# Work moved from VectorE and GpSimd to ScalarE in a fused attention and two-layer MLP kernel

### What does this kernel compute?

```python
for t in range(S):                       # attention: B, H, S, D = 4, 8, 768, 48
    ar, ai = a_re_n[:, :, t, :, None], a_im_n[:, :, t, :, None]   # a scaled so that |a| <= 0.999
    S_re, S_im = ar * S_re - ai * S_im + k_t v_t, ar * S_im + ai * S_re
    y[:, :, t] = einsum('bhd,bhde->bhe', q[:, :, t], S_re)
x = y as (3072, 384)
for e in range(4):                       # MoE, F = 1024 for each expert
    out += p[:, e:e + 1] * (np.maximum(x @ w1[e], 0.0) @ w2[e])
h = out @ w_in                           # second MLP, F = 2048
result = np.maximum(0.01 * h, h) @ w_out
```

### What does the change do?

The leaky ReLU of the second MLP is now two ScalarE Prelu activations that read the same PSUM tile, one rounded into the high part and one kept in full. The DVE maximum and the ACT copy of its result are gone. The score blocks of levels 6 and 7 are written into A by ScalarE copies, two and one of them, each of one square block (32 or 64 partitions). The negated plane of each level of T is a ScalarE copy with scale -1; it used to be a GpSimd subtraction. The GpSimd products of a level wait for it. The low part of y (the `xt` subtraction) is after p0 and r0 of the next chunk, one slot later. At tree level 6, the Q work of a batch's first chunk and the K work of its last chunk, whose results nothing reads, is left out. The loop of phases is written out.

```diff
@@ -37,12 +37,13 @@
 
 PE_AT = {0: ["s0", "s1"], 3: ["s2"], 4: ["s3"], 6: ["s4"], 7: ["s5"], 9: ["s6"], 10: ["s7"],
          12: ["t"], 13: ["y"], 14: ["u"]}
-ACT_AT = {0: ["k1"], 1: ["n1"], 2: ["x3", "n2"], 4: ["k2", "x4"], 5: ["k3", "x5"], 6: ["x6"], 7: ["k4"],
-          8: ["x7", "k5"], 10: ["k6"], 12: ["t"], 13: ["+k0", "y", "+x1"], 14: ["+v"], 15: ["s", "+x2"]}
+ACT_AT = {0: ["k1"], 1: ["n1"], 2: ["x3", "n2"], 4: ["k2", "x4"], 5: ["k3", "x5"], 6: ["x6"], 7: ["+g0", "k4"],
+          8: ["+g1", "x7", "k5"], 9: ["+g2"], 10: ["+g3", "+g4", "m6", "k6"], 11: ["+g5", "+g6", "+g7", "m7"], 12: ["t"], 13: ["+k0", "+x1"], 14: ["y", "+v"],
+          15: ["s", "+x2"]}
 DVE_AT = {0: ["p1", "q1", "m0"], 1: ["r1", "a1", "m1"], 2: ["p2", "r2"], 3: ["q2", "m2", "n1"],
           4: ["a2", "p3", "q3", "n2"], 5: ["m3", "r3", "a3", "p4", "q4"], 6: ["n3", "m4", "n4", "r4"],
-          7: ["a4", "p5", "q5", "m5"], 8: ["r5", "a5", "p6", "q6"], 9: ["m6", "r6"], 10: ["a6", "m7"],
-          12: ["+q"], 13: ["y"], 14: ["+p0", "+r0", "+q0"], 15: ["s"]}
+          7: ["a4", "p5", "q5", "m5"], 8: ["r5", "a5", "p6", "q6"], 9: ["r6"], 10: ["a6"],
+          12: ["+q"], 13: ["+p0", "+r0"], 14: ["y", "+q0"], 15: ["s"]}
 POOL_AT = {2: ["a"], 4: ["b"], 5: ["+d"], 6: ["c"], 7: ["t0"], 8: ["t1"], 9: ["t2", "t3"], 10: ["t4", "t5", "t6"], 14: ["+z"]}
 
...
@@ -194,15 +196,11 @@
 
             return not (isinstance(G, int) and G == 0)
 
-        def phases(eng, phase):
+        def phases(phase):
 
             phase((0, 0), None)
-            phase((0, 1), (0, 0))
-            with eng.Fori(0, B - 2) as b:
-                phase((b + 1, 0), (b, 1))
-                phase((b + 1, 1), (b + 1, 0))
-            phase((B - 1, 0), (B - 2, 1))
-            phase((B - 1, 1), (B - 1, 0))
+            for g in range(NBLK - 1):
+                phase(((g + 1) // 2, (g + 1) % 2), (g // 2, g % 2))
             phase(None, (B - 1, 1))
 
...
@@ -210,7 +208,7 @@
             n = n_of(b, c)
             par = c % 2
             ar, ai = (ins[:, par, i].rearrange("p a b -> p (a b)") for i in (2, 3))
-            i = n * 9
+            i = n * 8
             if step == "a":
                 eng.wait_ge(n_act, n * 4 + 2)
                 eng.tensor_tensor(n_sq[:], n_mag[:], n_err[:], ALU.add).then_inc(n_pool, 1)
@@ -231,9 +229,6 @@
                 eng.wait_ge(s_rdy, floor((n - 1) * 2))
                 eng.tensor_tensor(T[0][:, par, 0], ar, n_num[:], ALU.mult).then_inc(n_pool, 1)
                 eng.tensor_tensor(T[0][:, par, 2], ai, n_num[:], ALU.mult).then_inc(n_pool, 1)
-                eng.wait_ge(n_pool, i + 8)
-                eng.tensor_tensor(T[0][:, par, 1], zero[:].broadcast_to([P, WIDTH]), T[0][:, par, 2],
-                                   ALU.subtract).then_inc(n_pool, 1)
 
         block = ctx.enter_context(nc.Block())
...
@@ -376,19 +371,18 @@
 
                 n = n_of(b, c)
                 J = WIDTH >> (l + 1)
-                i = n * 28 + 4 * l
+                i = n * 21 + 3 * l
                 Tl = T[l][:, c % 2].rearrange("p s (j two) -> p s j two", two=2)
                 Tn = T[l + 1][:, c % 2]
                 second = Tl[:, 0::2, :, 1]
                 u1, u2 = (x[:, :, 0:J] for x in (pt1, pt2))
-                pool.wait_ge(n_pool, n * 9 + 9)
+                pool.wait_ge(n_pool, n * 8 + 8)
+                pool.wait_ge(t_neg, n * (LV + 1) + l + 1)
                 pool.wait_ge(t_step, floor(i))
                 pool.tensor_tensor(u1, second, Tl[:, 0:1, :, 0].broadcast_to([P, 2, J]), ALU.mult).then_inc(t_step, 1)
                 pool.tensor_tensor(u2, second[:, ::-1], Tl[:, 1:3, :, 0], ALU.mult).then_inc(t_step, 1)
                 pool.wait_ge(t_step, i + 2)
                 pool.tensor_tensor(Tn[:, 0::2], u1, u2, ALU.add).then_inc(t_step, 1)
-                pool.wait_ge(t_step, i + 3)
-                pool.tensor_tensor(Tn[:, 1], zero[:].broadcast_to([P, J]), Tn[:, 2], ALU.subtract).then_inc(t_step, 1)
 
...
@@ -448,14 +442,24 @@
                 ar, ai = (ins[:, c % 2, i].rearrange("p a b -> p (a b)") for i in (2, 3))
                 if step == 1:
                     act.wait_ge(in_ld[c % 2], landed(b, c))
-                    act.wait_ge(n_pool, floor(n * 9))
+                    act.wait_ge(n_pool, floor(n * 8))
                     act.activation(n_mag[:], ar, ACT.Square).then_inc(n_act, 1)
                     act.activation(n_err[:], ai, ACT.Square).then_inc(n_act, 1)
                 else:
-                    act.wait_ge(n_pool, n * 9 + 1)
+                    act.wait_ge(n_pool, n * 8 + 1)
                     act.activation(n_mag[:], n_sq[:], ACT.Sqrt).then_inc(n_act, 1)
                     act.wait_ge(n_act, n * 4 + 3)
                     act.activation(n_err[:], n_mag[:], ACT.Square).then_inc(n_act, 1)
+
+            def negate(b, c, l):
+
+                n = n_of(b, c)
+                if l:
+                    act.wait_ge(t_step, n * 21 + 3 * l)
+                else:
+                    act.wait_ge(n_pool, n * 8 + 8)
+                act.wait_ge(s_rdy, floor((n - 1) * 2))
+                act.activation(T[l][:, c % 2, 1], T[l][:, c % 2, 2], ACT.Copy, scale=-1.0).then_inc(t_neg, 1)
 
             def expand(n, c, s):
...
@@ -486,7 +490,23 @@
                 if l == 1:
                     act.wait_ge(k_zero, n + 1)
                 act.wait_ge(sc_done, floor(n * 8 + (l + 1 if l > 1 else 0)))
+                if l == LV - 1 and c[1] == CB - 1:
+                    act.sem_inc(k_cpd, 1)
+                    return
                 act.activation(half(K[:, l % 2], m, 1), half(K[:, (l - 1) % 2], m, 1), ACT.Copy).then_inc(k_cpd, 1)
+
+            def merge(n, s):
+
+                act.wait_ge(sc_done, n * 8 + s + 1)
+                act.wait_ge(y_done, floor(n))
+                act.wait_ge(zeroed, 1)
+                act.wait_ge(masked, n * 6 + 6)
+                m = 1 << (s - 1)
+                src = sc[:, s % 2].rearrange("p (h t) -> p h t", h=H)
+                for j in range(64 // m):
+                    at = 2 * m * j
+                    act.activation(A[at:at + m, :, at + m:at + 2 * m], src[at:at + m, :, j * m:(j + 1) * m],
+                                   ACT.Copy).then_inc(merged, 1)
 
             def attend(b, c, what):
...
@@ -546,19 +570,15 @@
                             act.activation(hid[:, j % RH, 0], hps[:, j % 2, 0:TB], ACT.Relu).then_inc(h_act, 1)
                         else:
                             act.wait_ge(h_lo, G * SL + j - RG + 1)
-                            act.activation(act_t[:, (j - J1) % RG], hps[:, j % 2, 0:TB], ACT.Copy, scale=0.01)\
+                            act.activation(hid[:, j % RH, 0], hps[:, j % 2, 0:TB], ACT.Prelu, alpha=0.01)\
+                                .then_inc(h_leak, 1)
+                            act.activation(act_t[:, (j - J1) % RG], hps[:, j % 2, 0:TB], ACT.Prelu, alpha=0.01)\
                                 .then_inc(h_act, 1)
-                        if j > J1:
-                            gate_hi(G, j - 1)
-                        elif j == 0 and has_before(G):
-                            gate_hi(G - 1, SL - 1)
                     if att:
                         for what in ACT_AT.get(j % SLC, []):
                             attend(att[0], att[1] * CT + j // SLC, what)
                     if piece_at(moe, j) is not None:
                         split_high(piece_at(moe, j))
-                if att is None:
-                    gate_hi(G, SL - 1)
 
             def split_high(j):
 
@@ -567,21 +587,18 @@
                     act.wait_ge(w_st[j % 2], j // 2 * 16)
                 act.activation(w_split[:, j % 2, :, 0], w_raw[:, j % RW], ACT.Copy).then_inc(w_hi, 1)
 
-            def gate_hi(G, j):
-                act.wait_ge(h_gate, G * J2 + j - J1 + 3)
-                act.activation(hid[:, j % RH, 0], act_t[:, (j - J1) % RG], ACT.Copy).then_inc(h_hi, 1)
-
             norm(0, 0, 1)
             norm(0, 0, 2)
+            for l in range(LV + 1):
+                negate(0, 0, l)
             act.wait_ge(zeroed, 1)
             for what in ("k0", "x1", "v", "x2"):
                 attend(0, 0, what)
-            phases(act, phase)
+            phases(phase)
 
 
         @block.vector
         def _(dve):
-            dve.sem_inc(h_gate, 2)
             dve.sem_inc(o_free, 3)
             for half_ in range(2):
...
@@ -646,9 +663,12 @@
             def products_q(n, b, c, l):
                 m, J, Tl, tmp, re, im = level(c, l)
                 if l:
-                    dve.wait_ge(t_step, n * 28 + 4 * l)
+                    dve.wait_ge(t_neg, n * (LV + 1) + l + 1)
                 q = half(Q[:, c % 2], m, 1)
                 dve.wait_ge(q_rdy, n * 8 + l + 1)
+                if l == LV - 1 and c == 0:
+                    dve.sem_inc(q_prod, 2)
+                    return
                 if l < 2:
...
@@ -799,10 +829,10 @@
                     G = moe[0] * 2 + moe[1]
                     probabilities(G)
```

(79 more changed lines are left out.)

### Where does the old version spend its time?

One profiled execution on the slowest core, in us unless ns is written; L12 is line 12 of the kernel. 1 busy time (PEld: TensorE's weight loads), 2 busy tenths in 40 slices (PEclk: granted clock), 3 DMA queues, 4 the chain that ended last, 5 costly groups with the idle time before them and its releaser, 6 DMA issues.

```text
span 2126.1 us, 33413 instructions
## 1 busy us (share of the span) xinstructions
PE 1790.9 (84%) x11112; PEld 1751.4 (82%) x11112; DVE 1668.3 (78%) x2139; ACT 704.2 (33%) x1314; POOL 898.1 (42%) x999
## 2 busy tenths in 40 slices
PE   1444579888899899898899798898998898999999
PEld 1444579878899798888899798898898898899999
DVE  8998897788886987967976987968977887966223
ACT  2233334243233342333332442333332342323112
POOL 6875764635523524515514435416425335320000
PEclk9566699899999999999999999999999999999999
DMA  2665489775664564554664555654655555545876
GB/s 60 174 200 158 141 272 320 246 237 185 187 197 139 162 202 155 175 166 147 188 193 147 164 185 158 182 168 150 203 182 155 167 176 167 167 159 182 265 223 219
DMA packets 154675, 389.28 MB, mean 183 GB/s; under 512 B 17024, under 2 KB 47744, under 8 KB 152192
## 3 DMA queue, kind: packets, MB, share of 16 engines
q1 hardware_dynamic: 154496, 387.04, 58.2%
HBM read 344.51 MB, written 42.47 MB: 182 GB/s over the span
## 4 chain that ended last, share of the span: by engine, by line
PE 42%; DVE 39%; issue 16%; ACT 1%; DVEq 1%; POOL 1%; DMA 0%; ACTq 0%; SPq 0%; POOLq 0%
PE ops L995 16%; PE hps L981 15%; DVE pk L674 7%; DVE pq L654 6%; DVE pq L655 6%; PE yps L937 5%; DVE pk L673 4%; DVE A L700 3%; PE sc L897 2%; DVE K L686 2%; DVE hid L848 2%; DVE Q L680 2%; PE sc L950 1%; DVE hid L852 1%; PE sc L912 1%
## 5 line engine op out<-in xcount | busy, mean ns | idle before, releaser
L995 PE MATMUL ops<-wb,hid 128*128 128x384 f32 x3456 | 682.4, 342 | 34.6 <-DVE hid L852 33.8
L995 PEld LDWEIGHTS ops<-wb,hid 128*128 128x128 f32 x3456 | 598.8, 190 | 42.0 <-DVE hid L852 26.3
L981 PE MATMUL hps<-xt,wa 128*128 128x384 f32 x2304 | 467.6, 348 | 99.0 <-DVE hid L848 97.3
L981 PEld LDWEIGHTS hps<-xt,wa 128*128 128x128 f32 x2304 | 419.7, 196 | 112.8 <-DVE hid L848 57.3
L897 PE MATMUL sc<-qx,K 128*128 128x128 f32 x2304 | 322.2, 300 | 103.4 <-DVE K L686 98.8
L897 PEld LDWEIGHTS sc<-qx,K 128*128 128x128 f32 x2304 | 317.3, 216 | 109.4 <-issue 88.8
L546 ACT ACTIVATE hid<-hps 128x384 fp32r<-128x384 f32 x256 | 125.8, 492 | 667.4 <-PE hps L981 665.6
L470 ACT ACTIVATE qx<-Q 64x512 f32<-64x512 f32 (+1 forms) x336 | 202.6, 603 | 251.4 <-DVE Q L680 229.3
L981 PE MATMUL hps<-x2t,wa 128*128 128x384 f32 x1152 | 227.3, 344 | 30.9 <-DVE act_t L824 25.3
L981 PEld LDWEIGHTS hps<-x2t,wa 128*128 128x128 f32 x1152 | 205.3, 193 | 40.5 <-DVE act_t L824 18.9
L848 DVE SCALAR_TENSOR_TENSOR hid<-hps,hid 128x384 fp32r<-128x384 f32 x256 | 139.7, 546 | 117.5 <-ACT hid L546 117.4
(11 more groups left out here) (95 smaller groups left out, 2132.3 us busy)
## 6 DMA issues: line engine op xcount, KB each, us to landing
wa<-split SPq DMA_DIRECT2D x384, 384.0 KB, 3.3
wb<-split SPq DMA_DIRECT2D x384, 384.0 KB, 4.0
split<-w_split SPq DMA_DIRECT2D x48, 768.0 KB, 4.2
ins<-heads_in SPq DMA_DIRECT2D x48, 384.0 KB, 7.6
w_raw<-w SPq DMA_DIRECT2D x64, 192.0 KB, 4.4
vd<-values SPq DMA_DIRECT2D x24, 192.0 KB, 3.7
out<-acc SPq DMA_DIRECT2D x8, 576.0 KB, 3.4
w_raw<-w_in SPq DMA_DIRECT2D x16, 192.0 KB, 4.7
```

Of the source, the lines that this page charges most:

```text
L981: mm = pe.matmul(hps[:, j % 2, 0:TB], w[:, a, k], x[:, c, k], start=(k + a + c == 0), stop=(k == KT_ - 1 and a == 1))
L995: mm = pe.matmul(ops[:, t, 0:DM], hid[:, j % RH, a, t * C:(t + 1) * C], wb[:, j % RB, c], start=first and a + c == 0, stop=last and a == 1)
```

### How fast was the old version?

| | |
|---|---|
| median of 3 runs | 2130.54 us (2129.3 to 2132.79) |
| span of the profiled execution | 2126.1 us |
| busy PE, PEld | 1790.9 us (84%), 1751.4 us (82%) |
| busy DVE | 1668.3 us (78%) |
| busy ACT | 704.2 us (33%), x1314 |
| busy POOL | 898.1 us (42%), x999 |
| chain that ended last, by engine | PE 42%, DVE 39%, issue 16%, ACT 1%, POOL 1% |
| first 300 us | PE busy 136.39, DVE 271.41, POOL 205.31 us |
| 300 to 1960 us (attention and MLP together) | PE busy 1493.7 of 1660 us, granted clock 0.95 to 0.99 |
| 1960 us to the end (MLP alone) | PE busy 160.80 of 166 us, DVE 48.51 us |
| ACT table loads | 2, 1.3 us each |
| POOL negations of T at 128x512, x256, x128, x64 | 31.5, 22.6, 13.2, 10.2 us in 24 chunks |
| DVE Q products and sum at one level | 1038, 1018 and 952 ns |
| DVE K products and sum at one level | 861, 1267 and 1154 ns |

### What did the forecast say?

The prediction took PE and DVE to bound the kernel together. From 2130 us it took 72 us of gain (some 60 between 300 and 1960 us, 12 before) and added 10 us: 2068 us, 2025 to 2115 us in 8 cases of 10.

### What happened to the run time?

Change in run time: +0.44%.

The kernel after takes 2138.52 us (median of 6 runs, 2137.27 to 2143.19) against 2131.03 us of before in the same comparison: a ratio of 1.0044, 95% interval 1.003 to 1.0058. It is slower by 0.4%, where 2068 us was forecast.

The account below looks back on a forecast made before the run.

Parts of the forecast that it names:

- its term for this hand-over between ScalarE and GpSimd: In-order ScalarE waits for GpSimd's tree in five slots of each chunk, delaying relus and Q and K copies: 10 us lost.
- the start: The DVE-bound first 300 us: 12 us were to be gained there.
- about 170 us less to do: DVE over the whole kernel: 138 us of work shed plus 30 to 40 us less slowing by GpSimd.
- 60 us of it would come back: Between 300 and 1960 us: 40% of PE's 166 us of idle time, some 60 us, gained.
- 70 counted: Leaky ReLU of the second MLP: DVE sheds 128 maxima, 70.4 us.
- 43 counted: Score blocks of levels 6 and 7: DVE sheds 48 of 168 predicated copies at 0.89 us, 43 us.
- 30 to 40 counted: DVE work slowed beside GpSimd: 30 to 40 us saved as the GpSimd negations go.
- 40% of PE's idle time: Between 300 and 1960 us PE idles 166 us; 40% of it, some 60 us, was taken as gain.
- counted little: xt subtraction moved behind p0 and r0: idles DVE less than 174 us, but PE mostly works then; little gain.
- some 90 us of GpSimd negations: GpSimd's negations of T, some 90 us, go; 30 to 40 us of slowed DVE work counted for them.
- the case in which it stalls every chunk: ScalarE-GpSimd hand-over stalls 1 us in five slots of 23 chunks: 115 us, time about 2175 us; slower had chance 0.12.

### Why was the prediction wrong?

The change made the kernel slower by 0.4% (2131.0 to 2138.5 us), and the main cause is one position in ScalarE's order. The copy of a chunk's last score block stood behind the last negations of the next chunk's decay tree. Each negation waits for a GpSimd product, PE's K transposes wait for the copy, and MLP matmuls stand behind the transposes. With that copy alone moved ahead of three negations the kernel took 2077.9 us: 60.6 us less, for the same work on every engine. The sum of the prediction failed at its term for this hand-over between ScalarE and GpSimd, 10 us, and second at the start, from which it expected 12 us and which came 25 us later.

*What bounds the kernel, and what DVE sheds.* The prediction said that PE and DVE bound it together, that DVE would have about 170 us less to do, and that 60 us of it would come back between 300 and 1960 us. DVE shed less, 116 us: alone, the two Prelus took 45 us off its busy time (70 counted), the score copies 22 (43 counted) and the negations 26 (30 to 40 counted). But the gain was there: with the negations left on GpSimd the kernel took 2078.9 us, 50 us below before of the same comparison, and with them on ScalarE in a better order 2069.4. The sum did not fail for want of a gain. That 2069.4 lies beside the forecast of 2068 is chance: against before, that kernel's third chunk was ready 14 us later, where 12 us were to be won, and from there to the last chunk it took 67 us less, where 60 were counted.

*Which DVE work was worth something.* The prediction priced all of it alike, at 40% of PE's idle time, and that was wrong in its parts. The Prelu alone gave 33 us (2095.4 us) for 45 us of DVE work: PE had waited for these results 45 times, 59.1 us in all, and these waits went, though its waits for DVE's K grew by 35 us. The score copies alone gave nothing (2129.5 us) for 22 us off DVE's busy time: PE's waits stayed as they were, 13.8 us where it had waited 15.5 us for the last copy. The later xt subtraction, of which the prediction "counted little", gave 8 us (2078.9 against 2087.2 with the negations on GpSimd), and DVE's idle time in front of it fell from 178 to 162 us. The left-out level-6 work was not run alone; how much of the rest is its share stays open.

*Contention with GpSimd.* "30 to 40 us of slowed DVE work" go with the negations: alone, their move took 26 us off DVE's busy time, and 5 us off the kernel (2123.5 us, ratio 0.9975). Behind these 5 us stand 18 us lost by the time the third chunk was ready and 19 us won from there to the last. (It counted some 90 us of GpSimd negations; before, they took 101.) The mechanism was right and the size somewhat too high; how much of the 19 us is DVE's shorter work and how much GpSimd's shorter tree was not run apart. The Trainium skill, SBUF — State Buffer, Who interferes with whom, states that a DVE instruction with two SBUF inputs contends with a GpSimd instruction that reads SBUF. The trace agrees: the same product took 0.68 us beside an idle GpSimd and 1.78 us beside a GpSimd product.

*The hand-over between ScalarE and GpSimd: the step that failed.* The prediction named it, took 10 us for it, and gave the case in which it stalls every chunk 115 us. It reasoned about what a held ScalarE delays (relus, Q and K copies) and not about which single step stands last behind the chain and who waits for that one. The last score copy was the step with PE right behind it. PE waited 74.4 us for score copies, 28.3 us once the last one stood first. Of the 60.5 us between the two profiled executions 54 lie between the third and the last chunk; behind the first 300 us the waits for score copies went from 41.2 to 1.9 us. 18 us were not even waits but the same matmuls at a lower granted clock (0.926 against 0.937 over the whole). The waits for ScalarE's K copies, as large in the kernel after (69.0 us), were not the loss: they were 68.5 us once the one copy had moved. Giving the copies back to DVE had the same effect (2066.5 us). And behind the start the negations alone cost nothing, where the copy was still DVE's: neither part was bad there, and only both together were.

*The start.* The prediction expected 12 us from the DVE-bound first 300 us; instead the third chunk was ready 25 us later. There ScalarE's K copies, weight splits and expanded Q (the copy of Q that the score matmuls read) stood behind negations, and PE's first score matmul on expanded Q began at 42.4 us against 34.9. Six of the first eight negations behind it gave 7 us (2131.4 us). With the score copies first, moving the K copies of slots 7 and 8 and the first expanded Q ahead of negations as well gave nothing more (2069.6 against 2069.4 us): in the first 300 us PE's 47.0 us of waiting for ScalarE's K became 36.8 us more for DVE's K, the third chunk was ready 6 us earlier, and the rest took 6 us longer. With the negations of the first four chunks on GpSimd, and the others on ScalarE with the copies first, the kernel took 2048.4 us, 21 us below the same order with all on ScalarE. Its third chunk was ready 20 us earlier, and here the later phases had not absorbed the late start. Of the versions that were run it is the fastest, 3.8% below before.

The written-out loop changed nothing (0.9998), and no table load was added for Prelu: ScalarE had two in the whole trace, as before.

### What carries over to other kernels?

When work moves to an engine that issues in order, list every step that comes behind a new wait, and for each the engine that waits for it; a step whose inputs were long ready belongs ahead of a chain that hands over between two other engines, as here, where one such swap was worth 60 us of 2138. Try parts alone and also the whole with one part taken out: the negations alone gained 5 us and cost 60 in company, which either view by itself would have misread. Read a small difference by stages too: these 5 us were 18 lost in the start and 19 won behind it. Price freed engine time by the waits that it ends, not by its length: 45 us of DVE work gave 33 us in one place, and 22 us gave nothing in another. Part of the ended waits comes back elsewhere: 59 us of them gave the 33.

### What did the runs show of the hardware?

A wait of PE can cost more than its length. Behind 4.11 us of idling in the kernel after, the granted clock of the stretch was 0.50 (1.2 GHz), and nine matmuls of the MLP took 3.23 us instead of 1.72 to 1.83. Behind 0.73 us in the same place, with the one copy moved, it was 1.00 (2.4 GHz). Over the whole, these two kernels differed by 18 us of PE's busy time next to 42.5 us of its idle time.

The hand-over itself was cheap. A small level of the tree takes the same time with the negation on either engine, from the rows of one level's negation to the next one's before the first phase: 1.09 us on ScalarE, in the kernel after, and 1.15 us on GpSimd, in the kernel before. DVE was idle in the first and at work in the second; GpSimd's products and sum took 0.22 to 0.23 us each in both.

```profile
38.88 0.22 ACT L462 ACTIVATE T<-T 128x16 f32<-128x16 f32 x1 [0.97 <-POOL T L385]
...
39.97 0.21 ACT L462 ACTIVATE T<-T 128x8 f32<-128x8 f32 x1 [0.87 <-POOL T L385]
```

```profile
44.51 0.21 POOL L391 TENSOR_TENSOR T<-zero,T 128x16 f32<-128x16 f32 x1
...
45.66 0.20 POOL L391 TENSOR_TENSOR T<-zero,T 128x8 f32<-128x8 f32 x1
```

The contention runs both ways. In the timeline of after, a GpSimd product of 128x16 (L383 at 760.00) took 1.20 us beside DVE's product of 128x1024, where the same form took 0.23 us in the start, with DVE idle (L383 at 39.41).
